# Splitting the rotation of the last stage by part (sines first), with a two-step reduction modulo 2 pi

### What does this kernel compute?

```python
theta = x @ w_theta
cos_t, sin_t = (np.cos(theta), np.sin(theta))
zr = x * cos_t
zi = x * sin_t
yr = np.einsum('ts,bsd->btd', w_tok_r, zr)
yi = np.einsum('ts,bsd->btd', w_tok_i, zi)
y = yr + yi
u = x + y
return (u + np.maximum(u @ w_ch, 0.0)).astype(np.float32)
```

### Which lines change?

Four things are changed in the last stage. The angle is reduced with two constants in place of three (one VectorE operation less for each tile). ScalarE takes the sine first, then |angle|, then the cosine. The high and the low parts of z are made for the sines' part first and then for the cosines' part, each with its own instruction of 128x512 in place of one of 128x1024 for both; the cosine comes behind the sines' high part on ScalarE. And TensorE mixes the sines' part (w_tok_i) first, waiting for the low part of each half by itself.

```diff
-TWO_PI_HI, TWO_PI_MID = 6.28125, 0.0019350051879882812
-TWO_PI_LO = 2 * np.pi - TWO_PI_HI - TWO_PI_MID
+TWO_PI_HI = 6.28125
+TWO_PI_LO = 2 * np.pi - TWO_PI_HI
...
                 act.wait_ge(s_e_rr, n + 1)
                 wait(act, s_e_z, 2 * n)
+                act.activation(trig[:, 1, :], ang[:, n % 2, :], ACT.Sin).then_inc(s_e_trig, 1)
                 act.activation(ang_a[:], ang[:, n % 2, :], ACT.Abs).then_inc(s_e_ang, 1)
-                act.activation(trig[:, 1, :], ang[:, n % 2, :], ACT.Sin).then_inc(s_e_trig, 1)
+                z_high(n, 1)
                 act.wait_ge(s_e_ang, n + 1)
                 act.activation(trig[:, 0, :], ang_a[:], ACT.Sin, scale=-1.0, bias=half_pi[:, 0:1]).then_inc(s_e_trig, 1)
-
-            def z_high(n):
-                act.wait_ge(s_e_z, 2 * (n + 1))
+                z_high(n, 0)
+
+            def z_high(n, part):
+                act.wait_ge(s_e_z, 2 * n + 2 - part)
                 wait(act, s_e_y, QT * (n - 1))
-                act.copy(z_hi[:, n % 2, :, :], z[:]).then_inc(s_e_zh, 1)
+                act.copy(z_hi[:, n % 2, part, :], z[:, part, :]).then_inc(s_e_zh, 1)
...
                     rotation(m)
-                    z_high(m)
...
             def rotate(n):
 
-                dve.wait_ge(s_e_trig, 2 * (n + 1))
-                wait(dve, s_e_zl, n)
-                for m in range(2):
-                    dve.tensor_tensor(z[:, m, :], x_tok[:, n, :], trig[:, m, :], ALU.mult).then_inc(s_e_z, 1)
-                if n + 3 < NT:
-                    weigh(n + 3)
-                dve.wait_ge(s_e_z, 2 * (n + 1))
-                dve.wait_ge(s_e_zh, n + 1)
-                low(z_lo[:, n % 2, :, :], z[:], z_hi[:, n % 2, :, :]).then_inc(s_e_zl, 1)
+                wait(dve, s_e_zl, 2 * n)
+                for k, part in enumerate((1, 0)):
+                    dve.wait_ge(s_e_trig, 2 * n + k + 1)
+                    dve.tensor_tensor(z[:, part, :], x_tok[:, n, :], trig[:, part, :], ALU.mult).then_inc(s_e_z, 1)
+                    if part == 0 and n + 3 < NT:
+                        weigh(n + 3)
+                    dve.wait_ge(s_e_z, 2 * n + k + 1)
+                    dve.wait_ge(s_e_zh, 2 * n + k + 1)
+                    low(z_lo[:, n % 2, part, :], z[:, part, :], z_hi[:, n % 2, part, :]).then_inc(s_e_zl, 1)
...
                 then(ins)
-                then(dve.scalar_tensor_tensor(a, ang_k[:], -TWO_PI_MID, a, ALU.mult, ALU.add))
                 then(dve.scalar_tensor_tensor(a, ang_k[:], -float(TWO_PI_LO), a, ALU.mult, ALU.add))
                 dve.tensor_scalar(a, a, PI_BELOW, -PI_BELOW, ALU.min, ALU.max).then_inc(s_e_rr, 1)
...
-            def mix(n, part):
+            def mix(n, half):
 
                 b, j = n // QT, n % QT
+                part = 1 - half
                 w_hi, w_lo = ((wtr_hi, wtr_lo), (wti_hi, wti_lo))[part]
-                if part == 0:
-                    pe.wait_ge(s_e_zl, n + 1)
-                    if b == 0:
-                        pe.wait_ge(s_w_lo, n + 2)
+                pe.wait_ge(s_e_zl, 2 * n + half + 1)
+                if half == 0 and b == 0:
+                    pe.wait_ge(s_w_lo, n + 2)
                 for i in range(QT):
-                    if part == 0 and n == 0 and i == theta_bank(1):
+                    if half == 0 and n == 0 and i == theta_bank(1):
                         pe.wait_ge(s_e_rr, 2)
-                    if part == 0 and n == QT:
+                    if half == 0 and n == QT:
                         pe.wait_ge(s_e_u, i + 1)
                     q = slice(i * P, (i + 1) * P)
                     last = exact(ps[:, i, :], [((w_hi[:, j, q], w_lo[:, j, q]),
                                                 (z_hi[:, n % 2, part, :], z_lo[:, n % 2, part, :]))],
-                                 part == 0 and j == 0, part == 1 and j == QT - 1)
-                    if part == 1:
+                                 half == 0 and j == 0, half == 1 and j == QT - 1)
+                    if half == 1:
                         last.then_inc(s_e_y, 1)
```

### What does the profiler show before the change?

The page is one execution under the profiler, slowest core; times in us unless marked ns, Lnnn a source line. Parts: engine busy times, 40 slices in busy tenths (PEclk is TensorE's granted clock), DMA queues, the critical chain, the costliest instruction groups (busy, mean ns, idle before and its releaser), DMA issues.

```text
span 539.4 us, 9507 instructions
## 1 busy us (share of the span) xinstructions
PE 504.4 (94%) x3420; PEld 440.0 (82%) x3421; DVE 280.2 (52%) x639; ACT 196.4 (36%) x412; POOL 109.7 (20%) x114
## 2 busy tenths in 40 slices
PE   9899999427999999999999999998999999999997
PEld 9688877317999999999899899986788878888886
DVE  5678887563311414141542531287997685555243
ACT  3988887111011414132423411335444232222010
POOL 3997860002011212122222221000000000000000
PEclk9999999856899999999999999999999999999999
DMA  8554328391510819192992800060000000000012
GB/s 334 209 188 148 112 68 344 120 395 58 186 39 28 353 72 365 61 390 53 398 378 77 363 18 25 19 233 1 0 1 0 2 0 21 19 20 20 21 50 86
DMA packets 19123, 71.12 MB, mean 132 GB/s; under 512 B 2702, under 2 KB 2702, under 8 KB 14864
## 3 DMA queue, kind: packets, MB, share of 16 engines
q1 hardware_dynamic: 16304, 63.93, 31.0%
q0 software_dynamic: 2640, 6.30, 3.3%
q10 hardware_dynamic: 144, 0.44, 0.2%
HBM read 62.53 MB, written 10.49 MB: 135 GB/s over the span
## 4 chain that ended last, share of the span: by engine, by line
PE 78%; DVE 8%; issue 5%; ACT 4%; DMA 4%; SPq 0%; POOLq 0%; POOL 0%; DVEq 0%; ACTq 0%
PE ps L1278 43%; PE ps L1307 20%; PE ps L1171 3%; PE ps L1208 3%; ACT prob L633 2%; DMA w_sb<-in_w_experts 2%; PE ps L1191 2%; PE ps L1134 2%; PE ps L1149 2%; PE ps L1293 1%; PE ps L1370 1%; DVE x_tok L833 1%; DMA x_tok<-y_rows 1%; DMA xin<-x_rows,rows_in 1%; PE ps L1331 1%
## 5 line engine op out<-in xcount | busy, mean ns | idle before, releaser
L1307 PEld LDWEIGHTS ps<-xT,w_sb 128*128 128x128 f32 x1024 | 119.2, 195 | 4.2 <-DVE xT L1027 1.7
L1307 PE MATMUL ps<-xT,w_sb 128*128 128x128 f32 x1024 | 119.8, 279 | 2.2 <-DVE xT L1027 1.5
L1013 DVE SCALAR_TENSOR_TENSOR hT_lo<-ps,hT_hi 128x512 fp32r<-128x512 f32 x32 | 22.1, 690 | 102.5 <-ACT hT_hi L684 102.3
L1022 DVE TENSOR_TENSOR w_lo<-w_sb,w_hi 128x1024 fp32r<-128x1024 f32 x32 | 37.0, 1219 | 39.2 <-ACT w_hi L695 39.2
L1278 PE MATMUL ps<-w_hi,hT_hi 128*128 128x512 f32 x128 | 51.5, 402 | 0.0
L633 ACT ACTIVATE prob<-raw,row_min 128x256 f32<-128x256 f32 (+1 forms) x96 | 45.9, 481 | 11.4 <-DVE row_min L866 11.4
L1278 PE MATMUL ps<-w_hi,hT_lo 128*128 128x512 f32 x128 | 50.1, 391 | 0.0
L684 ACT ACTIVATE hT_hi<-ps 128x512 fp32r<-128x512 f32 x32 | 19.1, 597 | 84.5 <-PE ps L1307 84.5
L1278 PE MATMUL ps<-w_lo,hT_hi 128*128 128x512 f32 x128 | 49.8, 389 | 0.0
L688 ACT COPY yout<-ps 128x512 f32<-128x512 f32 x16 | 9.4, 587 | 85.2 <-PE ps L1278 85.2
L695 ACT CAST w_hi<-w_sb 128x1024 fp32r<-128x1024 f32 x32 | 31.1, 1044 | 12.6 <-DVE slot_part L983 12.6
(11 more groups left out here) (194 smaller groups left out, 950.2 us busy)
## 6 DMA issues: line engine op xcount, KB each, us to landing
w_sb<-in_w_experts SPq DMA_DIRECT2D x32, 1024.0 KB, 9.2
v_sb<-in_vx SPq DMA_DIRECT2D x8, 640.0 KB, 4.0
q_raw<-in_q SPq DMA_DIRECT2D x8, 384.0 KB, 6.0
x_rows<-x_tok SPq DMA_DIRECT2D x2, 1536.0 KB, 8.7
x_tok<-y_rows SPq DMA_DIRECT2D x12, 256.0 KB, 4.8
out_x<-o_sb SPq DMA_DIRECT2D x12, 256.0 KB, 2.0
k_raw<-in_kx SPq DMA_DIRECT2D x7, 432.0 KB, 4.8
wtr<-in_w_tok_rT SPq DMA_DIRECT2D x6, 384.0 KB, 12.3
```

Source lines behind the costliest of these rows:

```text
L1013: dve.scalar_tensor_tensor(hT_lo[:, part, :], ps[:, 1 + half, :].rearrange("p (c q) -> p c q", c=4), 0.0, hT_hi[:, part, :].bitcast(F32), ...
L1022: dve.tensor_tensor(quarter(w_lo, par, q), quarter(w_sb, par, q), w2_hi_quarter(q).bitcast(F32), ALU.subtract).then_inc(s_w2_lo, 1)
L1307: last = pe.matmul(ps[:, 1 + half, f * P:(f + 1) * P], w_sb[:, par, c // 2, j:j + P], xT[:, c, :], start=(c == 0), stop=(c == DC - 1))
```

### How long did it take before?

| what | us |
|---|---|
| median of 3 runs | 540.93 |
| the profiled execution: its own time | 541.39 |
| its span in the trace | 539.4 |
| TensorE busy, whole span | 504.4 (94%) |
| VectorE busy, whole span | 280.2 (52%) |
| ScalarE busy, whole span | 196.4 (36%) |
| 359.60 to 369.00: TensorE / VectorE busy | 8.04 / 7.20 of 9.40 |
| 369.00 to 378.60: TensorE / VectorE busy | 8.73 / 8.63 of 9.60 |
| 378.60 to 431.00: TensorE / VectorE busy | 52.37 / 41.90 of 52.40 |
| 431.00 to 437.00: TensorE / VectorE busy | 5.38 / 5.68 of 6.00 |
| 437.00 to 533.00: TensorE / VectorE busy | 96.00 / 49.63 of 96.00 |
| TensorE waits for x_tok of line 1078 (first mix of tile 6) | 0.6, once |

### Faster or slower?

Run time stayed within half a per cent, down by 0.42%.

| | before | after |
|---|---|---|
| median of 5 runs, us | 541.33 (540.75 to 541.92) | 538.93 (538.36 to 539.88) |
| profiled execution, its own time / span in the trace, us | 541.39 / 539.4 | 538.4 / 536.6 |
| last stage in the trace, first theta to the end of the last o_sb, us | 180.39 (356.50 to 536.89) | 177.20 (356.86 to 534.06) |

The ratio of the times is 0.9958, 95% interval 0.9944 to 0.9972: 2.4 us faster, with 1.5 to 3.0 us inside the interval. The forecast was 537.3 us with a top of 538.7, so the kernel got faster by less than was forecast. The last stage itself (called the stage from here on) got 3.19 us shorter.

A forecast was written before the change was run, and what follows sets the result against it. TensorE's own work was taken as the bound from about 378.6 us on, with gains at the stage's start and tile 6: 1.6 + 1.4 + 0.6 = 3.6 us, 540.9 to 537.3 us, range 536.6 to 538.7.

The forecast's parts named there:

- First mix: Start of the last stage, tile 0: the first mix moves from 369.0 to 367.4, 1.6 us gained.
- Mix of tile 1: Start of the stage: the sines' half comes near 374.6, before TensorE is free at 375.6; the 1.4 us wait goes.
- Tile 2's angle "just in time": Theta of tile 3 needs this third angle at 379.7; it was to come about 379.6.
- VectorE's round for a tile: VectorE's 9.65 us between two z_lo: loses 0.7 and gains some 0.3 of waits between halves.
- Tile 6: The reduction ahead of the x_tok sum is 0.7 shorter, so TensorE's 0.6 us wait goes.
- The way in which it would have been slower: Cosine behind the sines' cast: 0.5 us waits in each of ten tiles, about 542.3 us; slower given 0.02.
- TensorE is the limit there: From about 378.6 us to the end TensorE never idles but for one 0.6 us wait.

### Why the forecast had the direction right and the size too large

**The main cause of the measured 2.4 us.** At the start of the last stage TensorE is faster than the chain that feeds it (angle, sine, product, high part, low part), and that chain runs through VectorE's queue. The change takes 0.72 us for each tile out of that queue and lets the mix start on half the data; the last stage (from the first theta to the end of the last o_sb in the trace) shrinks from 180.39 to 177.20 us. The shorter reduction alone takes 2.30 us off it, the split by part alone 0.16, both 3.19. So the reduction in two steps is the larger part, and the split pays only on top of it, where it adds 0.89; if TensorE waits for both halves before it takes the first, the stage is 1.02 us longer again. Alone the split turns the waits for z_lo (2.3 us before) into waits for the next angles (1.7 us), because VectorE's queue still sets the pace.

**First mix: forecast 1.6 us sooner, measured 1.62 on the trace's clock and 1.98 counted from the first theta.** The reason given was right: the sines' low part is ready (365.82) before TensorE has finished the turn of tile 3. That the start agrees to 0.04 us (367.36, forecast 367.4) is luck. The forecast left TensorE's own point, the turn of tile 3 at 366.96, where it was in the trace of before. Counted from the first theta, which was 0.36 us later in the changed kernel's trace, this turn came at 10.15 us in place of 10.46: theta of tile 2 had stood behind its x2T_lo, which VectorE makes after the reduction of tile 0's angle, and with the reduction shorter it starts 0.24 us sooner (7.30 in place of 7.54). With the shorter reduction alone the turn comes at 10.16, and with the split alone at 10.74. Theta of tile 2 before:

```profile
363.30 0.68 DVE L1038 TENSOR_TENSOR x2T_lo<-ps,x2T_hi 128x512 fp32r<-128x512 f32 x1
...
364.04 0.50 PE L1278 MATMUL ps<-wth_hi,x2T_hi 128*128 128x512 f32 x1
```

and in the changed kernel:

```profile
362.89 0.68 DVE L1039 TENSOR_TENSOR x2T_lo<-ps,x2T_hi 128x512 fp32r<-128x512 f32 x1
...
364.16 0.48 PE L1278 MATMUL ps<-wth_hi,x2T_hi 128*128 128x512 f32 x1
```

**Mix of tile 1: forecast 1.4 us more, measured 1.22.** It goes without a wait, as forecast. The 1.4 was read wrongly: it is the longest of two waits for z_lo, and in the timeline of before that one stands before the first mix (1.36), while tile 1's is 0.90:

```profile
368.98 0.50 PE L1278 MATMUL ps<-z_hi,wtr_hi 128*128 128x512 f32 x1 [1.36 <-DVE z_lo L1038]
...
378.63 0.50 PE L1278 MATMUL ps<-z_hi,wtr_hi 128*128 128x512 f32 x1 [0.90 <-DVE z_lo L1038]
```

So it is partly luck that 1.4 came near. The whole gap is larger than the wait listed, because the listed idle time is counted from the modelled end of a matmul (0.39 us long) and matmuls follow each other every 0.227 us.

**Tile 2's angle "just in time": this step failed.** The forecast had it at 379.6 for theta of tile 3, which could start at 379.7, and so no wait. It ended at 380.26, theta could have started at 379.87 and started at 380.40, and the lead (how much sooner than in the kernel before, counted from the first theta) fell from 3.20 to 2.68 us. Counted from the first theta the angle came 0.3 us later than forecast (23.40 for 23.1), and TensorE was there 0.2 us sooner (23.01 for 23.2), because theta of tile 2 had started sooner.

The term of the sum that was mis-sized is VectorE's round for a tile. It was to lose 0.4 us net (0.7 for the dropped step, less 0.3 for waits between the halves). It lost 0.24: where the sine is ready in time, products and low parts now take 4.18 us from the first product to the last z_lo (373.10 to 377.28) and took 3.71 (374.87 to 378.58), so the split gives back 0.47 of the 0.72. The waits for ScalarE are about 0.33 of it (0.76 and 0.36 for 0.79), as allowed for. What was left out is the cost of one more instruction: two subtractions of half the size take 0.16 us more than one of the whole. Of the 0.3 us by which the angle came late on VectorE's side this is 0.16; another 0.1 is that tile 0 ended that much later than forecast.

With 1.74 us of VectorE's work on the mixing weights moved behind that angle the wait was gone and the stage 0.60 us shorter, 176.60. The late angle thus cost about one sixth of the 3.6 us that were forecast, and what made it late was the work ahead of it in VectorE's queue.

**Tile 6: forecast 0.6 us, measured 0.72, and then 0.31 lost.** The wait for x_tok went, and it went with the shorter reduction alone, while it stayed with the split alone. Not forecast: the turn of tile 9 uses the bank from which uT_lo of tile 0 is read, and VectorE reaches that only after tile 7's two halves; from tile 7's first product to the start of uT_lo it takes 4.09 us now and took 3.61. A 0.2 us wait for uT_lo stands in every trace with the split and in none without.

**The sum.** 1.98 + 1.22 - 0.52 + 0.72 - 0.31 + 0.10 (small gaps after tile 9) = 3.19 us in the stage, where 3.6 were forecast. The three gains that were forecast came to 3.92; the two new waits took back 0.83. The time was 538.9 us and not 537.3, so the miss is 1.6 us, and the stage explains 0.4 of it.

**The rest of the miss lies outside the stage.** It is 0.4 us of the base (541.33, and not 540.93) and 0.8 us by which the total gained less than the stage. The medians differ by 2.4 us, and by 2.85 in a second timing; the stage by 3.19 in the first pair of traces and 3.22 in the second. The start of the stage was spread over 355.0 to 358.5 us in eight traces, and the stage of either kernel repeated within 0.05 us. The forecast took 540.93, a median of three runs that had themselves spread over 1.2 us, as an exact base, and its range of +1.4 us had room for a lost wait but not for this scatter as well. Whether 0.3 to 0.8 us of the difference is a real delay ahead of the stage that the split brings, or chance, isn't settled: the changed kernel's stage started later than that of the kernel before in both pairs of traces (0.36 and 2.6 us), but in both pairs the lag arose in the experts' last output and in the transfer of x_tok, which the change doesn't touch, and one kernel with the split started as early (355.76) as the one with the shorter reduction alone (355.81). In other kernels the total gained more than the stage: by 1.4 us with the shorter reduction alone, by 0.2 with the split alone, and by 0.65 with the weight work moved. That speaks for chance and doesn't prove it.

**The way in which it would have been slower** was that the cosine stands behind a cast that waits for the mix two tiles back, so that every later tile waits. VectorE's work for a tile does take nearly 0.5 us longer, but not for that reason: in the whole stage ScalarE's casts waited for a mix once, 0.7 us. Such waits in the changed kernel (total, times, longest):

```profile
ACT z_hi L721 <- PE ps L1278: 0.7, 1, 0.7
```

From the turn of tile 9 to the end the lead only moves from 3.09 to 3.19 us: TensorE is the limit there, as the forecast said.

The Trainium skill, in Perfetto Trace Analysis, section Optimizing Scalar/DVE Operations, says that where ScalarE and VectorE aren't saturated but cause bubbles on other engines, "breaking up instructions may allow work to be completed sooner". The traces agree only in part: the first half did come sooner, but in this stretch VectorE was nearly full (8.63 us busy of 9.60 before), and the split alone gave 0.16 us. The same section of the Trainium skill says that grouping into larger operations helps an engine that is saturated, because each instruction has a cost of its own; here two subtractions of 128x512 are 2 x 0.693 = 1.39 us against 1.225 for one of 128x1024, and two casts 2 x 0.622 = 1.24 us against 1.051.

### What carries over to other kernels?

When a faster producer is to end a consumer's wait, follow the consumer to its next two or three waits on the same producer: work split for latency makes the producer's round longer, and the gain stops where the next item falls due. Ask of a split "which item does the engine owe next, and how late will that be", and try first what makes the round shorter; here the one instruction dropped was by itself worth far more than the split by itself (2.30 against 0.16 us). And hold a forecast of half a per cent against the scatter of what the change doesn't touch; where one stage repeats within 0.05 us and the total doesn't, judge the mechanism by the stage's own time.

### What did the runs show of the hardware?

A short wait costs TensorE more than the list of waits says. The wait listed as 0.4 us delayed the first matmul behind it by 0.53 us against the 0.227 us beat, and the group of 16 that followed (theta and the turn) took 3.20 us in place of 3.07, at a granted clock of 1.00 throughout. The first matmul after a wait is recorded with 0.47 to 0.50 us in place of 0.39, but so is the first behind a group of turns that waited for nothing (0.48 at 367.36). With the weight work moved so that the wait was gone, the stage was 0.60 us shorter. Of the difference, 0.16 us is in how the list counts: it counts from the modelled end of a matmul, 0.39 us after its start, while the next could have started after 0.227. What causes the rest isn't shown.
